# The first block's fifth-tile attention steps, one half-step later in a fused attention and two-layer kernel

**Trace summary.** One profiled execution on the slowest core, in us unless ns is written; L12 is line 12 of the kernel. 1 busy time (PEld: TensorE's weight loads), 2 busy tenths in 40 slices (PEclk: granted clock), 3 DMA queues, 4 the chain that ended last, 5 costly groups with the idle time before them and its releaser, 6 DMA issues.

```text
span 1646.2 us, 22353 instructions
## 1 busy us (share of the span) xinstructions
PE 1635.5 (99%) x8154; PEld 1400.0 (85%) x8154; DVE 884.3 (54%) x1415; ACT 652.2 (40%) x1206; POOL 243.2 (15%) x373
## 2 busy tenths in 40 slices
PE   8999999999999999999999999999999999999999
PEld 7788888888888888888888898898898998988998
DVE  8666464364644636544344566456456456456443
ACT  4432222222222222222245656445445445445443
POOL 3513011020120110200134651000000000000000
PEclk9999999999999999999999999999999999999999
DMA  9423232132232223311314535544544544634531
GB/s 220 107 68 99 55 90 72 37 109 65 79 79 62 74 64 91 85 54 42 113 52 160 205 135 167 176 121 133 179 121 127 185 119 122 192 115 119 158 115 65
DMA packets 179981, 182.25 MB, mean 111 GB/s; under 512 B 87648, under 2 KB 112096, under 8 KB 179872
## 3 DMA queue, kind: packets, MB, share of 16 engines
q1 hardware_dynamic: 174352, 162.73, 34.6%
q0 software_dynamic: 5520, 18.09, 3.0%
HBM read 136.18 MB, written 44.56 MB: 110 GB/s over the span
## 4 chain that ended last, share of the span: by engine, by line
PE 97%; DVE 1%; DMA 1%; ACT 0%; SPq 0%; POOL 0%; issue 0%; ACTq 0%
PE h_banks L775 8%; PE h_banks L776 8%; PE h_banks L780 8%; PE y_banks L794 8%; PE y_banks L795 8%; PE y_banks L796 8%; PE h_banks L828 7%; PE h_banks L829 7%; PE h_banks L831 7%; PE y_banks L856 5%; PE y_banks L854 5%; PE y_banks L858 5%; PE a_banks L854 3%; PE a_banks L856 3%; PE a_banks L858 3%; PE a_banks L717 2%
## 5 line engine op out<-in xcount | busy, mean ns | idle before, releaser
L1244 ACT ACTIVATE act_buf<-h_banks 128x512 f32<-128x512 f32 x144 | 86.1, 598 | 414.0 <-PE h_banks L780 414.0
L1010 DVE TENSOR_TENSOR act_buf<-h_banks,act_buf 128x512 f32<-128x512 f32 x144 | 99.4, 690 | 275.7 <-ACT act_buf L1244 275.7
L775 PE MATMUL h_banks<-x_hi,wi_hi 128*128 128x512 f32 x576 | 230.0, 399 | 0.0
L828 PE MATMUL h_banks<-c_hi,w_ring 128*128 128x384 f32 x672 | 225.9, 336 | 0.0
L829 PE MATMUL h_banks<-c_hi,w_ring 128*128 128x384 f32 x672 | 225.2, 335 | 0.0
L794 PE MATMUL y_banks<-g_hi,wo_hi 128*128 128x512 f32 x576 | 225.0, 391 | 0.0
L776 PE MATMUL h_banks<-x_hi,wi_lo 128*128 128x512 f32 x576 | 224.9, 390 | 0.0
L796 PE MATMUL y_banks<-g_hi,wo_lo 128*128 128x512 f32 x576 | 224.2, 389 | 0.0
L795 PE MATMUL y_banks<-g_lo,wo_hi 128*128 128x512 f32 x576 | 224.2, 389 | 0.0
L831 PE MATMUL h_banks<-c_lo,w_ring 128*128 128x384 f32 x672 | 170.5, 334 | 0.0
L1094 DVE SCALAR_TENSOR_TENSOR r<-h,r 128x384 f32<-128x384 f32 x144 | 85.9, 597 | 128.5 <-ACT r L1311 128.5
(11 more groups left out here) (183 smaller groups left out, 2589.0 us busy)
## 6 DMA issues: line engine op xcount, KB each, us to landing
w_ring<-w_sums SPq DMA_DIRECT2D x280, 256.0 KB, 2.6
w_sums<-w_ring SPq DMA_DIRECT2D x56, 256.0 KB, 2.1
p_scratch<-ring SPq DMA_DIRECT2D x28, 384.0 KB, 2.4
x_raw<-x_scratch SPq DMA_DIRECT2D x6, 1536.0 KB, 7.8
x_scratch<-y_buf POOLq DMA_DIRECT2D x32, 256.0 KB, 2.7
ring<-in_q SPq DMA_DIRECT2D x496, 16.0 KB, 1.9
ring<-in_moe_w_out SPq DMA_DIRECT2D x29, 256.0 KB
y_buf<-p_scratch SPq DMA_DIRECT2D x56, 128.0 KB
```

What stands on the lines that cost most here:

```text
L775: e.matmul(bank, wi_hi[:, f, c, :], x_hi[:, n % 2, c, :], start=c == 0, stop=False)
L828: e.matmul(bank, w[:, 0, c, :], c_hi[:, r, c, :], start=opens and c == 0, stop=False, skip_group_check=True)
```

**Timings so far.**

| what | before |
|---|---|
| time, median of 3 runs | 1647.73 us (1647.38 to 1649.67) |
| profiled execution, its own time | 1648.0 us |
| profiled execution, span | 1646.2 us |
| PE busy | 1635.5 us (99%) |
| DVE busy | 884.3 us (54%) |
| ACT busy | 652.2 us (40%) |
| POOL busy | 243.2 us (15%) |
| mean granted TensorE clock | 1.00 |
| chain that ended last | PE 97%, DVE 1%, DMA 1% |

**Reference program.**

```python
# q, k, v: (8 batches, 8 heads, 576 tokens, 64)
k_p = k.reshape(B, H, 72, 8, D).mean(axis=3)
v_p = v.reshape(B, H, 72, 8, D).mean(axis=3)
attn = softmax(q @ k_p.transpose(0, 1, 3, 2) / sqrt(D))
x = (attn @ v_p).transpose(0, 2, 1, 3).reshape(4608, 512)

h = x @ moe_w_in                       # (4608, 2048)
x = (h - tanh(h)) @ moe_w_out          # (4608, 512)

h = x @ moe2_w_in
g = where(h >= 1, h, where(h <= -1, 0, (h + 1) ** 2 / 4))
out = g @ moe2_w_out                   # (4608, 512)
```

**Modification.**

`base(4)` goes from 8 to 9, and `transpose_k` of batch 1 from slot 8 to slot 9. Every stage of tile 4 that is placed relative to `base(4)` moves by one half-step: the transposes of k and q from ahead of `form_h(4)` to ahead of `add_y(2)`, the scores and exponentials from ahead of `add_y(2)` to ahead of `form_h(5)`, the normalisation from slot 10 to 11, and the transposes of P from slot 12 to 13. The loads of q for tile 5, whose slots begin at `base(4) + 1`, move from slots 9 to 11 to slots 10 and 11. The pooling of k and v and all other tiles keep their slots.

```diff
         def base(t):
             n, j = divmod(t, TPB)
-            return (8, 14, 20, 25)[j] if n == 1 else 2 * FC * (n - 1) + (3, 9, 17, 23)[j]
+            return (9, 14, 20, 25)[j] if n == 1 else 2 * FC * (n - 1) + (3, 9, 17, 23)[j]
 
-        at(8, "transpose_k", 1)
+        at(9, "transpose_k", 1)
```

**After the run.** The edit hardly moved the run time (-0.12%).

| what | before | changed |
|---|---|---|
| time, median of 22 runs each | 1647.31 us (1646.34 to 1650.04) | 1645.70 us (1645.18 to 1647.42) |
| ratio to before | | 0.9988, 95% interval 0.9983 to 0.9994 |
| profiled execution, its own time | 1648.0 us | 1645.57 us |
| profiled execution, span | 1646.2 us | 1643.8 us |
| PE busy | 1635.5 us (99%) | 1634.6 us (99%) |

By the two medians the change makes the kernel 1.6 us faster; the ratio of 0.9988 stands for 2.0 us, its interval for 1.0 to 2.8 us. That is small, but clear of the noise of 22 runs.

What follows compares the result with a forecast made beforehand. TensorE was taken to bound the kernel, busy 1635.5 of 1646.2 us. Its 1.63 us hole less perhaps 0.1 us at seams gave about 1.5 us off 1647.73: 1646.2 us, between 1645.0 and 1647.9.

Steps and rivals of the forecast that it cites:

- The rival: Next tile's q loads, sharing the weights' queue: held back, TensorE waits, 1.5 us and another 1 lost, 1648.7 us; no own chance.
- seams: New joins in TensorE's reordered work around form_h(4): perhaps 0.1 us lost, taken off the 1.63 us of idle time.

**Why the prediction was right.**

The main cause of the measured gain is one wait. Before the change TensorE stood idle for 1.63 us at the transposes of the second batch's keys, until VectorE had pooled the last head; now `form_h(4)`, the 12 matmuls of the fifth step's hidden columns, whose operands were ready, runs in that time. With that last head pooled one half-step earlier and no stage of the fifth tile moved, the wait was 0.15 us and the kernel took 1645.93 us against 1647.85 for the kernel before in the same session (ratio 0.9990, interval 0.9980 to 1.0001), near the changed kernel's 1645.70 us. Of its 8 runs at a mean clock of 1.000, 7 took under 1646 us; none of the 19 such runs of the kernel before did. With both cures together it took 1645.94 us. With the fifth tile's later stages and the next tile's loads of q moved, but the transposes back at their old place, the wait was there again (2.43 us) and the kernel took 1648.26 us. In the traces the stretch that the change affects, from the last quarter of `add_y(1)` (the matmuls ahead of the hole) to the first matmul of the sixth tile's scores, was 24.54 us before, 22.70 with the change alone and 22.71 with both.

Point by point:

- `form_h(4)` was to start near 47.8 us in place of 50.15 and take 2.9 us; it started at 47.65 and took 2.72.
- The transposes were to come at about 50.6 us, after the last key and without a wait. They came at 50.37, with the key pooled at 49.44.
- ScalarE's copy of q was to be ready at about 53.8 us, just ahead of the scores at 54.0. It was ready at 53.03, and the scores began at 53.89. The order of ScalarE's work was as forecast, tanh and the rounding of g first, but the delay by them was put at 1.2 us and was 0.75: the copy ended 2.05 us after the transposes were over, where it was 1.30 before, since ScalarE began tanh at 50.57, while TensorE still transposed. The margin, 0.86 us, is what the change lives on: with the transposes moved but the scores left where they were, TensorE waited 1.86 us for this very copy and the kernel took 1647.45 us.
- The softmax of the fifth tile was to have the same four half-steps before its probabilities P are transposed. It has, but less of a margin: the probabilities were ready at 60.71 us for a transpose at 62.48 before, and at 62.45 for one at 63.32 now. No wait came of it.
- The rival, late loads of the next tile's q that hold TensorE up, did not come about. VectorE's reordering of that q took place at 66.23 us, earlier than the 68.16 us of before, and TensorE has no wait from there to the end of the first layer.
- The gain was mis-sized: 1.63 us of idle time less 0.1 for seams was to take 1.5 us off. The stretch became 1.84 us shorter. A matmul row lasts 0.39 us while the next one starts 0.23 us after it. Idle time is counted from the end of the row, so the hole in units of lost starts was 49.49 - 47.70 = 1.79 us (47.70 being 0.23 us after the last matmul started, at 47.47), and the seams cost nothing: the transposes, 0.66 us from their start to the next matmul before, took 0.61 us behind `form_h(4)`. The time of 1646.2 us was forecast from the first three runs' 1647.73 us; the median of 22 is 1647.31 us, and 1645.70 was measured, 0.5 us lower and inside 1645.0 to 1647.9. Most of that 0.5 us is the start from three runs, 0.42 us too high. The range also holds the 1647.31 us of the kernel before, so that the time alone would have fallen inside it with no gain at all; it is the trace that bears the mechanism out.

What made the key late is readable in the same trace, though the prediction did not use it. VectorE's split of g ahead of the pooling took 2.08 us, while GpSimd was splitting a weight. The same instruction took 0.68 us at 38.26 us, when GpSimd was idle (timelines before, DVE and then POOL):

```profile
38.26 0.68 DVE L1015 TENSOR_TENSOR g_lo<-act_buf,g_hi 128x512 fp32r<-128x512 f32 x1
...
42.64 0.68 DVE L1004 TENSOR_TENSOR wo_lo<-early,wo_hi 128x512 fp32r<-128x512 f32 x1
43.24 0.68 DVE L1004 TENSOR_TENSOR wo_lo<-ring,wo_hi 128x512 fp32r<-128x512 f32 x1
...
46.42 2.08 DVE L1015 TENSOR_TENSOR g_lo<-act_buf,g_hi 128x512 fp32r<-128x512 f32 x1
48.42 1.01 DVE L915 TENSOR_REDUCE prob<-k_wait 72x64 f32<-72x512 f32 x1
```

```profile
42.43 2.64 POOL L1429 TENSOR_TENSOR wi_lo<-ring,wi_hi 128x512 fp32r<-128x512 f32 x1 [5.64 <-ACT wi_hi L1224]
...
46.66 1.28 POOL L1429 TENSOR_TENSOR wi_lo<-ring,wi_hi 128x512 fp32r<-128x512 f32 x1
```

The 1.4 us by which that row is longer are most of the hole. By the Trainium skill, "GPSIMD Engine Reference", section "Specifications", GpSimd shares its SBUF interfaces with VectorE and contends with VectorE's instructions that have two SBUF inputs. The split of g is such an instruction, and the trace agrees in that one of two such rows is stretched where they overlap, but it is not always VectorE's: beside the two weight splits of VectorE at 42.64 and 43.24 us, 0.68 us each, it is GpSimd's row that took 2.64 us in place of 1.28. In the kernel with only the later stages moved, GpSimd's weight splits came later: one was over at 46.51 us and the next began at 49.38. The split of g between them, at 48.57 us, took 0.67 us, with GpSimd's pooling of v beside it. That fits, but it came of a late weight and not of an edit; no run took GpSimd's work away from there, so this part is read from overlaps and was not tested.

What stays open: whether the hole made the clock fall in the kernel before too. In the profiled execution with only the later stages moved, TensorE stood idle for 2.43 us and the clock then was 0.50 for about 3 us, at a cost of 1.5 us. In the profiled execution of the kernel before, after 1.63 us of idle time, it stayed at 1.00. Of all runs with the hole at its old place in that session, 21 of 44 had a mean clock below 1.000; of the runs with the key pooled earlier 8 of 22 had, of those with only the transposes moved 3 of 11, and of the changed kernel's own 3 of 22, in another session. These counts are too few and too mixed to say that the change makes such runs rarer.

**What to carry to other kernels.**

When the engine that sets the end waits at a stage for another engine, look for work of its own behind that stage that is already ready, and swap the two; before doing so, count what the displaced stage's consumer needs in between, since moving only the first of two dependent stages turned a 1.6 us wait into one of 1.9 us. A nearly equal cure can lie on the other engine: one pooling step placed a half-step earlier cut the same wait to 0.15 us. When pricing a hole between pipelined matmuls, take the lost starts and not the idle figure, and compare traces over a stretch that leaves out the start-up and one-off waits elsewhere.

**What the runs showed of the hardware.**

- The clock of TensorE fell from 2.4 to 1.2 GHz (granted 1.00 to 0.50) in one execution, where 2.43 us of idle time lay between two busy phases, and came back about 3 us after TensorE had resumed. In another execution 1.86 us of idle time left it at 1.00:

```profile
50.20:53.30 3.10, 1.24 (x18) 1.00 (x18) 1.32 (x2) 2.19 (x5) 2.94 (x5) 1.00 0.31 90
```

  (This is the kernel with only the transposes moved; the columns are the window, its length, busy us of PE, PEld, DVE, ACT and POOL with their instructions, the granted clock, the DMA share and GB/s.) By the Trainium skill, "TensorE: Matmul & The Clock Gate", section "What's actually happening", the clock has two states, 1.2 and 2.4 GHz, the lower one after idleness; the trace agrees, with a granted clock of 0.50 behind the idle time and of 1.00 later. A short wait can thus cost more than its own length: 2.43 us of idle time were followed by matmuls that took 1.5 us more than the same ones at full clock.
- The landing of one weight chunk varied between executions of almost equal programs, so that ScalarE waited 0.34, 2.0 or 3.2 us for it. Where it waited 3.2 us, with the transposes at their old place, the last key came later and the hole was 2.43 us in place of 1.63. With `form_h(4)` in the hole a late key has 2.7 us more (47.65 to 50.37) before TensorE waits for it; that this makes the times steadier was not shown.
